# Remainders of weights and inputs moved from VectorE to GpSimd, with another order of scalings and reciprocals

### What is the reference?

```python
# attention: B, H, S, D = 4, 8, 576, 64
scores = scale * np.matmul(q, k.transpose(0, 1, 3, 2))
cum = np.cumsum(np.log(np.clip(f, 0.0001, 1.0)), axis=-1)
decay = cum[:, :, :, None] - cum[:, :, None, :]
scores = np.where(causal, -1000000000.0, scores + decay)
scores = scores - np.max(scores, axis=-1, keepdims=True)
attn = np.exp(scores)
attn = attn / (np.sum(attn, axis=-1, keepdims=True) + 1e-09)
x = heads_side_by_side(np.matmul(attn, v))      # 2304 x 512
# gated layer, d_ff 1536
x = (1 / (1 + np.exp(-(x @ w_gate))) * (x @ w_val)) @ w_out
# second layer, d_ff 2048
h = x @ w_in
out = np.where(h > 0, h, np.exp(np.minimum(h, 0)) - 1) @ w2_out
```

### What was edited?

The weight parts of steps 4 to 21 and the input slices of the attention get their remainders on GpSimd (`part_lo` and `x_lo` there) instead of on VectorE. The twelve parts of w_val, one in each of the steps 4 to 15 before, are spread anew over steps 4 to 17, with two in steps 13 and 15 and none in 6, 8, 10 and 11; those of steps 18 to 21 stay. Each remainder of a part now directly follows its rounded part. VectorE takes the reciprocals of head s-1 before the minimum of head s's tile 4. GpSimd masks tile 2 behind the scalings of tiles 0, 1 and 2 of the head before, not ahead of them.

```diff
--- before.py
+++ after.py
@@ -374,7 +374,7 @@
             return out2_w(c - C_OUT)
 
 
-        CUT_STEP = {4 + j: [j] for j in range(U1)}
+        CUT_STEP = {4: [0], 5: [1], 7: [2], 9: [3], 12: [4], 13: [5, 6], 14: [7], 15: [8, 9], 16: [10], 17: [11]}
         CUT_STEP.update({18 + i: [C_GO + i] for i in range(EARLY_GO)})
         CUT_FIRST = [C_GO + EARLY_GO, C_GO + EARLY_GO + 1]
         CUT_GO = {j: [c for c in range(C_GO + EARLY_GO + 2 * j + 2, C_GO + EARLY_GO + 2 * j + 4) if c < C_2] for j in range(U1)}
@@ -765,6 +765,21 @@
                 nc.gpsimd.tensor_scalar(part_slot(c)[:, 0], stage[:, c % 4], 1.0, 1.0, ALU.mult, ALU.mult
                                         ).then_inc(s_whi, 1)
 
+            def part_lo(c):
+
+                pool.wait_ge(s_whi, c + 1)
+                nc.gpsimd.tensor_tensor(part_slot(c)[:, 1], stage[:, c % 4], part_slot(c)[:, 0].bitcast(F32),
+                                        ALU.subtract).then_inc(s_wlo, 1)
+
+            def x_lo(visit, kk):
+
+                p = NK * visit + kk
+                w = tile_of(visit)[1]
+                hi_part, lo_part = halves_of(visit)
+                pool.wait_ge(s_xhi, p + 1)
+                nc.gpsimd.tensor_tensor(lo_part[:, kk, 0:w], xp[:, p % 2, 0, 0:w], hi_part[:, kk, 0:w].bitcast(F32),
+                                        ALU.subtract).then_inc(s_xlo, 1)
+
             def add_x(visit, kk):
                 p = NK * visit + kk
                 w = tile_of(visit)[1]
@@ -830,6 +845,7 @@
                 cut_v_lo(s - 2)
                 for c in CUT_STEP.get(s, []):
                     part_hi(c)
+                    part_lo(c)
                 if s == 0:
                     double_k(s)
                     hide(s, 4)
@@ -839,10 +855,12 @@
                 if s in X_STEP:
                     add_x(*X_STEP[s])
                 hide(s, 3)
-                hide(s, 2)
+                if s in X_STEP:
+                    x_lo(*X_STEP[s])
                 scale(s - 1, 0)
                 scale(s - 1, 1)
                 scale(s - 1, 2)
+                hide(s, 2)
                 scale(s - 1, 3)
                 scale(s - 1, 4)
 
@@ -1259,12 +1277,8 @@
                 cut_lo(hid[:, r, 1, 0:w], xp[:, n % 4 // 2, r, 0:w], hid[:, r, 0, 0:w]).then_inc(s_g2lo, 1)
 
             for s in STEPS:
+                total(s - 1)
                 maxima(s, 4)
-                total(s - 1)
-                for c in CUT_STEP.get(s - 1, []):
-                    part_lo(c)
-                if s in X_STEP:
-                    cut_x(*X_STEP[s])
                 maxima(s, 3)
                 maxima(s, 2)
                 pt_lo(s - 1, 1)
```

### What does the profiler show before the change?

How to read it: one execution, slowest core, us unless ns; L and a number is a source line. 1 busy time by engine, 2 the same in 40 slices (tenths; PEclk the granted TensorE clock), 3 DMA queues, 4 the chain that set the end, 5 groups by cost and what they waited for, 6 DMA issues and landing times.

```text
span 1080.8 us, 16584 instructions
## 1 busy us (share of the span) xinstructions
PE 1055.4 (98%) x5718; PEld 928.9 (86%) x5718; DVE 579.5 (54%) x1192; ACT 530.1 (49%) x1174; POOL 399.2 (37%) x615
## 2 busy tenths in 40 slices
PE   7999999999999999999999999998998999999998
PEld 6988888888887878888899888998998988888887
DVE  6788777777653643323232244777778764332323
ACT  5777787787772222222222133667666662222222
POOL 4789888777751511000010134544354331000000
PEclk9999999999999999999999999999999999999999
DMA  5777789778743634223130301342333464434423
GB/s 124 180 211 214 159 227 225 198 213 210 201 124 123 211 88 146 69 79 96 49 98 2 117 20 40 98 170 94 132 132 108 148 222 147 137 105 128 136 79 117
DMA packets 148195, 145.36 MB, mean 134 GB/s; under 512 B 66640, under 2 KB 102992, under 8 KB 148112
## 3 DMA queue, kind: packets, MB, share of 16 engines
q1 hardware_dynamic: 147056, 144.04, 46.3%
q10 hardware_dynamic: 1056, 0.26, 0.1%
HBM read 97.00 MB, written 47.26 MB: 133 GB/s over the span
## 4 chain that ended last, share of the span: by engine, by line
PE 82%; DVE 6%; POOL 4%; ACT 3%; issue 2%; DMA 2%; SPq 1%; ACTq 0%; DVEq 0%; POOLq 0%
PE ps L1581 18%; PE ps L1441 16%; PE ps L1443 16%; PE ps L1442 16%; PE ps L1436 4%; PE ps L1417 4%; PE ps L1401 2%; PE ps L1402 2%; DVE wgo L1138 2%; PE ps L1379 2%; PE ps L1454 1%; POOL probs L734 1%; DMA stage<-in_moe_w_out_dram 1%; DVE late_acts L1243 1%; DVE wv L1138 1%
## 5 line engine op out<-in xcount | busy, mean ns | idle before, releaser
L1581 PE MATMUL ps<-wgo,hid 128*128 128x512 f32 x594 | 140.8, 393 | 1.9 <-DVE hid L1138 1.9
L1581 PEld LDWEIGHTS ps<-wgo,hid 128*128 128x128 f32 x594 | 112.5, 190 | 26.0 <-issue 2.2
L1138 DVE TENSOR_TENSOR hid<-xp,hid 128x512 fp32r<-128x512 f32 (+2 forms) x81 | 51.7, 638 | 126.1 <-ACT hid L1036 126.0
L1441 PE MATMUL ps<-acts,wgo 128*128 128x512 f32 (+2 forms) x306 | 110.6, 361 | 4.2 <-DVE late_vbuf L1138 4.2
L1036 ACT CAST hid<-xp 128x512 fp32r<-128x512 f32 (+1 forms) x80 | 46.1, 578 | 137.2 <-PE ps L1581 136.6
L1442 PE MATMUL ps<-acts,wgo 128*128 128x512 f32 (+2 forms) x306 | 110.4, 361 | 0.0
L1443 PE MATMUL ps<-acts,wgo 128*128 128x512 f32 (+2 forms) x306 | 110.3, 361 | 0.0
L1178 DVE CUSTOM_DVE_ANT_0 probs<-ps,decay 128x576 f32<-128x576 f32 (+4 forms) x160 | 74.7, 486 | 59.2 <-PE ps L1402 57.0
L1076 ACT ACTIVATE sig<-ps 128x512 f32<-128x512 f32 (+1 forms) x60 | 33.3, 555 | 142.5 <-PE ps L1443 142.5
L1441 PE MATMUL ps<-acts,wv 128*128 128x512 f32 (+2 forms) x262 | 102.3, 391 | 0.0
L773 POOL TENSOR_TENSOR xp<-xp 128x512 f32<-128x512 f32 (+1 forms) x28 | 35.7, 1276 | 167.2 <-DMA xp<-x_scratch 166.3
(11 more groups left out here) (199 smaller groups left out, 2440.1 us busy)
## 6 DMA issues: line engine op xcount, KB each, us to landing
hidden_scratch<-late_acts SPq DMA_DIRECT2D x96, 192.0 KB, 1.9
decay<-cum_scratch SPq DMA_DIRECT2D x62, 288.0 KB, 4.7
xp<-hidden_scratch SPq DMA_DIRECT2D x64, 256.0 KB, 2.7
xp<-x_scratch SPq DMA_DIRECT2D x48, 256.0 KB, 4.2
x_scratch<-xo SPq DMA_DIRECT2D x64, 144.0 KB, 3.0
val_scratch<-gval SPq DMA_DIRECT2D x36, 256.0 KB, 2.8
vbuf<-val_scratch SPq DMA_DIRECT2D x36, 256.0 KB, 2.7
stage<-in_moe_w_out_dram SPq DMA_DIRECT2D x28, 256.0 KB, 3.8
```

The lines of the kernel that those rows point to most:

```text
L1138: return nc.vector.tensor_tensor(dst, src, hi_part.bitcast(F32), ALU.subtract)
L1441: nc.tensor.matmul(o, w(0), x(0), start=start, stop=False)
L1581: last = nc.tensor.matmul(o, hid[:, n % 2, a, m * P:(m + 1) * P], out2_w(u)[:, lo, :], start=u == 0 and a + lo == 0, stop=u == U2 - 1 and ...
```

### How fast was the old version?

| | before |
|---|---|
| median of three runs | 1079.05 us (1078.53 to 1081.08) |
| the profiled execution's own time | 1082.57 us |
| its span | 1080.8 us |
| PE busy | 1055.4 us (98%) |
| DVE busy | 579.5 us (54%) |
| ACT busy | 530.1 us (49%) |
| POOL busy | 399.2 us (37%) |
| granted TensorE clock, mean | 0.995 |

### What was expected?

TensorE bounds the attention, GpSimd some heads. GpSimd's surplus of 8.8 us, less 2 us at each of two places and 0.8 us for the early heads, leaves 4 us more: 1083 us, range 1077.5 to 1087.5.

### Faster or slower?

The kernel now needs 1.7% more time.

The changed kernel takes 1097.73 us in the median of four runs (1095.24 to 1102.09), the kernel before 1079.37 us: a ratio of 1.0172, 95% interval 1.0135 to 1.0210. It is slower by 1.7%; 1083 us were forecast. The profiled execution took 1095.24 us, with a span of 1093.4 us against 1080.8 us.

A forecast was written before the change was run, and what follows sets the result against it.

The forecast's parts named there:

- The sizes of the parts: Attention, GpSimd: 28 added subtractions at 1.28 us each; a weight part costs 2.0 us, an input slice 2.9 us.
- The scalings: Attention, GpSimd: five scalings slowed beside VectorE's remainders, 3.52 against 2.57 us; each remainder removed gives back some 0.45 us.
- The step that failed: Steps 13 to 16, 18 and 19: GpSimd's idle waits, 2.12 and 0.86 us, absorb 2 us at each place.
- the surplus: GpSimd's need above TensorE's time: 45.0 against 39.7 us in steps 13 to 16, 23.4 against 19.9 in 18 and 19; 8.8 us.
- The early heads: Steps 4 to 11: need 8.8 to 9.7 us, no more than before; steps 7 and 9 may win 0.4 us each.
- The wait for ScalarE's rounding: Input slices on GpSimd: this wait plus two operations of 1.28 us each make 2.9 us per slice.
- The rival: GpSimd-paced heads: earlier reciprocals shorten the loop to TensorE's pace, later surplus absorbed, 1076 us; chance of faster 0.12.

### Why was the prediction wrong?

The forecast was 1083 us, slower by 4 us, and the changed kernel took 1097.73 us, slower by 18 us. The direction was right, the size was not.

- **The main cause, shown.** The remainders added to GpSimd are the whole cost of the changed kernel: they delay GpSimd's copy of the keys, without which TensorE can't start a head's scores, and TensorE's waits for that copy grew from 0.9 to 15.6 us. With 24 of the 28, the 12 weight remainders of w_val and the 12 input remainders, cut down to 8 of 512 columns (TensorE read the rounded parts in their place, so the result leaves their share out), everything else kept, the kernel took 1077.29 us, 0.24% under the kernel before. That 23.4 us more of busy time on an engine that was busy for 37% of the span cost 18 us is a matter of place. The weight remainders lie between the mask that needs the minimum of tile 3 and the copy of the keys. The input remainders lie behind the copy, and there they fill GpSimd's part of the same loop. With the weight parts, rounding and remainder, moved behind the copy the kernel took 1084.16 us, 13.6 us less with the same work.
- **The sizes of the parts were right.** One remainder on GpSimd was priced at 1.28 us and took 1.26 to 1.30 us. The scalings were to give back some 0.45 us for each remainder that left VectorE, 12.6 us for 28; they fell from 94.5 to 82.3 us.
- **The step that failed: GpSimd's idle waits "show how far it can fall behind before TensorE waits; scalings begun before the next minimum use them".** GpSimd's time was summed per head (6.8 us, and 2.0 us for a weight part, 2.9 us for an input slice) and set against TensorE's 9.93 us, as if its idle time could be filled by any of its work, and 4 us of the surplus were taken off as absorbed by that idle time. By the outcome it absorbed nothing. The head with two weight parts took 12.07 us from one copy of the keys to the next, where the sum gave 6.8 + 4.0 = 10.8 us: GpSimd idled 1.11 us in it for the minimum of tile 3, while TensorE idled 1.91 us for the keys. Even a turn with neither part nor slice (54.12 to 62.07 us) took 7.95 us and not 6.8. Two engines that both wait for each other in one head are the mark of a serial loop. From the copy of step 12 to that of step 21 the surplus was put at 8.8 us, of which 4.8 were to stay; it came to 10.5 us.
- **The early heads, the larger miss.** Steps 4 to 11 were to need no more than before, each priced alone at 8.8 or 9.7 us, and to win 0.8 us. From the key copy of step 2 to that of step 12 the kernel lost 8.4 us (some 1.5 us of it, by the ten value products that took 3.44 us in place of 1.92 us, at a lower clock), so 9.2 us of the miss lie here and 5.7 us in the steps behind. TensorE had only filler products there, but the loop is the same. The slice of one step and the weight part of the next fall between the same two copies of the keys: the turns with both (62.07 to 74.61 and 84.12 to 96.65 us) took 12.5 us each, their counterparts before 9.8 us. The wait for ScalarE's rounding, priced at some 0.3 us, took 1.0 to 1.4 us for three of these four slices. With the parts behind the keys this stretch took 93.65 us against 93.91 us before.
- **What the profiled pair hides.** The copy of the keys of step 31 started 17.0 us late, but the profiled span was only 12.6 us longer. The medians, 18.4 us apart, show nothing of it coming back. In the execution profiled before, the granted clock fell to 0.94 in two more windows of 30 us behind the attention than in the one profiled after. Ten value products took 3.44 us at the lower clock and 1.92 us at the full one, so two such falls are worth some 3 us of the 4.4 (an estimate from these numbers). Whether the stages behind the attention also gain from the change was not tested.
- **The rival, and a larger effect that nobody priced.** The strongest way to the other side was that the earlier reciprocals win so much time that the kernel takes 1076 us. Put into the kernel before alone, the new order took 1099.25 us, slower by 1.85%. In it VectorE's weight remainders meet the scalings on GpSimd already under way and take 2.99 us in place of 0.87 us. The changed kernel escapes this, since it has no such remainder on VectorE there. Order and moves are thus not additive: alone they cost about 19 and 20 us, together 18.
- **The order next to the moves.** What the earlier reciprocals win in the changed kernel itself stays open. With the old order put back in it, it took 1100.70 us, 3 us above the changed kernel's median, which was measured apart from it, and within the spread of the changed kernel's runs (1095.24 to 1102.09).
- **The new steps of the parts were not tested alone.** They were in place when the short remainders took 1077.29 us, so they cost nothing by themselves. Whether the full remainders would cost less in the old steps, with at most one part in each, stays open.

### What carries over to other kernels?

Before moving work to an engine with idle time, find the serial loop that its idle waits belong to, and put the work behind the instruction that the busy engine waits for: here the same weight parts cost 13.6 us less behind the copy of the keys than ahead of it. If two engines share an access to memory, reordering one of them can decide which of them is held (here a remainder on VectorE grew from 0.87 to 2.99 us), so a change of order needs the durations of both re-read, not only the waits. Changes made together, an order and a move, are each tried alone too: here each alone was as slow as both. And before the ends of two traces are compared, see whether the two executions stand for their kernels: here the medians lie 18.4 us apart, the spans profiled 12.6 us.

### What did the runs show of the hardware?

A VectorE subtraction of 128x512 with both inputs in SBUF took 0.68 to 0.95 us in the kernel before, where the first of a head began some 0.3 us ahead of GpSimd's scalings and a second followed it directly. With the order alone changed it took 2.99 us when it began 0.5 us behind the first of them. It was held through three scalings, a mask and two more scalings, and ended 0.54 us behind the last. Minima, which read one input from PSUM, kept their time (448 columns: 625 ns before, 616 ns with the order alone).

TensorE's granted clock fell in the changed kernel in a stretch, 60 to 90 us, where it was 1.00 before. In the trace after, TensorE idled 1.96 us for the keys at 75.53, and the ten value products behind it took 3.44 us, where the ten of a later head, at the full clock, took 1.92 us:

```profile
75.53 0.37 PE L1415 MATMUL ps<-k,q 128*128 128x288 f32 x1 [1.96 <-POOL k L752]
...
76.72 3.44 PE L1450 MATMUL ps<-pt,v 128*128 128x512 f32 x10
...
97.57 0.37 PE L1415 MATMUL ps<-k,q 128*128 128x288 f32 x1 [1.96 <-POOL k L752]
```

From 76.70 to 80.10 us the granted clock is 0.51, the lower of its two levels (1.2 GHz). The same idle time of 1.96 us at 97.57 was followed by no fall: from 90 to 120 us the clock is 1.00. So the length of the idle time alone doesn't decide it, and what does stays open.

Over the whole span, the four runs of the changed kernel had a granted clock of 0.997, 0.995, 0.992 and 0.991, with spans of 1093.4, 1094.3, 1097.5 and 1100.3 us, in the same order. The runs of the kernel before don't bear this out: at 0.995 they had spans from 1076.6 to 1081.9 us. How much of the changed kernel's spread is the clock's stays open; no run held it fixed.
